# A recurrent attention with two expert layers: the order of stores, lists, gathers and weight loads at the stage borders

**Profile.** One profiled execution on the slowest core, in us unless ns is written; L12 is line 12 of the kernel. 1 busy time (PEld: TensorE's weight loads), 2 busy tenths in 40 slices (PEclk: granted clock), 3 DMA queues, 4 the chain that ended last, 5 costly groups with the idle time before them and its releaser, 6 DMA issues.

```text
span 765.3 us, 16153 instructions
## 1 busy us (share of the span) xinstructions
PE 655.7 (86%) x4921; PEld 615.8 (80%) x4921; DVE 500.8 (65%) x1172; ACT 404.3 (53%) x749; POOL 285.0 (37%) x315
## 2 busy tenths in 40 slices
PE   1599899999898774899999999999943987999992
PEld 1486779897888674899999999999943987999992
DVE  5686889998888446356584585665524756677770
ACT  7685888796755320355473564654420544355540
POOL 4503133552234303332544536423235244255532
PEclk9899999999999976899999999999986999999997
DMA  8504522635222602351534524424302354565630
GB/s 267 187 27 142 177 55 86 180 116 155 61 48 87 198 22 66 126 169 67 193 114 143 195 86 172 141 93 171 103 34 100 96 167 140 182 207 199 211 96 21
DMA packets 68580, 97.61 MB, mean 128 GB/s; under 512 B 28194, under 2 KB 51244, under 8 KB 68524
## 3 DMA queue, kind: packets, MB, share of 16 engines
q1 hardware_dynamic: 58028, 82.06, 33.1%
q0 software_dynamic: 10496, 14.84, 6.1%
HBM read 86.79 MB, written 21.04 MB: 141 GB/s over the span
## 4 chain that ended last, share of the span: by engine, by line
PE 71%; DVE 7%; issue 7%; DMA 6%; ACT 4%; SPq 2%; POOL 1%; POOLq 0%; DVEq 0%; ACTq 0%
PE bank L2258 8%; PE bank L2260 7%; PE bank L2259 7%; PE bank L2275 5%; PE bank L2277 4%; PE bank L2276 4%; PE bank L1911 4%; PE bank L1925 3%; PE bank L1943 3%; PE bank L2291 3%; PE bank L2293 3%; PE bank L2292 3%; PE bank L2308 3%; PE bank L1961 2%; DMA x_a<-ysb 2%
## 5 line engine op out<-in xcount | busy, mean ns | idle before, releaser
L2258 PE MATMUL bank<-xh,w1h 128*128 128x256 f32 (+4 forms) x384 | 123.0, 320 | 10.4 <-issue 4.8
L1106 ACT ACTIVATE hh<-bank 128x256 fp32r<-128x256 f32 (+5 forms) x128 | 56.2, 439 | 134.3 <-PE bank L2260 134.3
L2259 PE MATMUL bank<-xh,w1l 128*128 128x256 f32 (+4 forms) x384 | 121.4, 316 | 0.0
L2260 PE MATMUL bank<-xl,w1h 128*128 128x256 f32 (+4 forms) x384 | 121.3, 316 | 0.0
L1655 DVE SCALAR_TENSOR_TENSOR hl<-bank,hh 128x256 fp32r<-128x256 f32 (+5 forms) x128 | 63.0, 492 | 54.4 <-ACT hh L1106 48.5
L711 POOL DMA_INDIRECT out<-yg,idx_o x64 | 67.3, 1051 | 78.5 <-DVE yg L1716 45.9
L2258 PEld LDWEIGHTS bank<-xh,w1h 128*128 128x128 f32 x384 | 74.1, 193 | 14.0 <-issue 13.8
L612 POOL TENSOR_TENSOR qk_t<-qk_t,ep 128x384 f32<-128x384 f32 x24 | 27.4, 1140 | 129.4 <-DMA qk_t<-in_qk 69.9
L2259 PEld LDWEIGHTS bank<-xh,w1l 128*128 128x128 f32 x384 | 74.2, 193 | 0.2
L2260 PEld LDWEIGHTS bank<-xl,w1h 128*128 128x128 f32 x384 | 74.0, 193 | 0.2
L1374 DVE TENSOR_TENSOR w2l<-raw,w2h 128x384 fp32r<-128x384 f32 x128 | 70.9, 554 | 1.0
(11 more groups left out here) (234 smaller groups left out, 1632.9 us busy)
## 6 DMA issues: line engine op xcount, KB each, us to landing
raw<-in_moe_w SPq DMA_DIRECT2D x32, 1536.0 KB, 6.9
a_t<-in_a SPq DMA_DIRECT2D x24, 384.0 KB, 4.9
qk_t<-in_qk SPq DMA_DIRECT2D x24, 384.0 KB, 4.7
x_a<-ysb SPq DMA_DIRECT2D x24, 196.0 KB, 3.7
vt<-in_v SPq DMA_DIRECT2D x24, 192.0 KB, 3.5
list<-nobody SPq DMA_DIRECT2D x2, 1536.0 KB, 10.9
out<-yg,idx_o POOLq DMA_INDIRECT x64, 2.6
xg<-x_a,idx_g POOLq DMA_INDIRECT x32, 5.3
```

Source lines behind the costliest of these rows:

```text
L1106: a_.activation(hh[:, f, 0:n], U[f % 3][:, 0:n], ACT.Relu).then_inc(s_hh[m], 1)
L2258: t.matmul(U[f % 3][:, 0:n], wh, xh[:, k_, 0:n], start=k_ == 0, stop=False)
L2259: t.matmul(U[f % 3][:, 0:n], wl, xh[:, k_, 0:n], start=False, stop=False)
L2260: i = t.matmul(U[f % 3][:, 0:n], wh, xl[:, k_, 0:n], start=False, stop=k_ == KC - 1)
```

**Timings so far.**

- median of 3 runs: 769.24 us (767.23 to 770.14)
- the profiled execution's own time, its span: 766.89 us, 765.3 us
- busy: TensorE, VectorE, ScalarE, GpSimd: 86%, 65%, 53%, 37%
- the chain that ended last: TensorE, VectorE, issue, DMA: 71%, 7%, 7%, 6%
- TensorE waiting for the addresses `idx_g` (filler behind them): 27.0 us in 2 waits
- TensorE waiting for `ysb` of VectorE: 11.7 us in 3 waits

**Computes.**

```python
# attention: for each of 4 x 8 heads, 768 steps, head width 48
S_re, S_im = (new_re + kv, new_im)          # decaying, turning state
y[:, :, t] = einsum('bhd,bhde->bhe', q[:, :, t], S_re)
# layer 0: 3072 tokens x 384, 8 experts, F = 1024
expert_idx = argmax(xn @ en.T / tau)
out[mask] = gate_w[mask, None] * (relu(x[mask] @ w1[e]) @ w2[e])
# layer 1: the same shapes; tokens with x @ w_skip <= 0 pass through
e_idx = argmax(xc @ w_gate)
out[do_compute] = xc + gate_w * (relu(xc[mask] @ w1[e]) @ w2[e])
```

**Patch.**

- SyncE: the store of row tile 16 goes ahead of the first weights; the last two decay transfers (`decay_out(5)`, `decay_in(5)`) are dropped; the stores of 20 to 23 are put in order. The weights of expert 1 of each layer wait for the first slot's gathers.
- The last chunk computes no new state (`state`, `state_sum`, `decay` of 20 to 23).
- A slot's gathers signal in two parts, the first 3 of 4 in layer 0 and the first 2 in layer 1; `rows_in` waits for the second part only where it comes to those tiles.
- `scatter` in layer 0 sends rows 0 and 1 as each is ready, then the lists, then rows 2 and 3.
- GpSimd's multiplications of pieces 2 and 3 wait for VectorE's products of pieces 0 and 1. TensorE's first filler begins at an earlier semaphore and has 52 transposes for 14.

```diff
+    FIRST = (3, 2)
@@ load_w
                     if e == 1:
                         sp.wait_ge(s_tab, m + 1)
+                        sp.wait_ge(s_xg[m], 16 * FIRST[m])
+                        sp.wait_ge(s_xg_more[m], 16 * (TJ - FIRST[m]))
@@ order on SyncE
-            decay_out(5)
...
-            decay_in(5)
+            row_out(16)
             first_weights()
-            row_out(16)
+            row_out(20)
+            row_out(21)
+            row_out(22)
             row_out(23)
-            row_out(21)
-            row_out(20)
-            row_out(22)
@@ decayed
+                if c == 0 and b >= 2:
+                    pool.wait_ge(s_prod, b - 1)
@@ gather
-                ....then_inc(s_xg[m], 16)
+                ....then_inc((s_xg if j < FIRST[m] else s_xg_more)[m], 16)
@@ scatter, layer 0
-                        pool.wait_ge(s_row, s + 1)
-                        for j in range(TJ):
-                            rows_back(j, s, par)
+                        pool.wait_ge(s_row0, s + 1)
+                        rows_back(0, s, par)
+                        pool.wait_ge(s_row1, s + 1)
+                        rows_back(1, s, par)
                         pool.wait_ge(s_empty, 33)
                         pool.wait_ge(s_send, s + 1)
                         for j in range(TJ):
                             g.indirect_dma_start(list_of[1], ...)
+                        pool.wait_ge(s_row, s + 1)
+                        rows_back(2, s, par)
+                        rows_back(3, s, par)
@@ VectorE, last chunk: state_sum(20..23) and decay(20..23) left out
@@ VectorE, results
-                    scaled(0)
+                    scaled(0).then_inc(s_row0, 1)
...
-                    scaled(1)
+                    scaled(1).then_inc(s_row1, 1)
@@ TensorE, rank
-                pe.wait_ge(s_added, NT if last else B * c + b + 3)
+                pe.wait_ge(s_added, min(B * c + b + (4 if last else 3), NT - B))
@@ TensorE
-            pe.wait_ge(s_lm, 1)
-            keep_busy(T[1], 14)
+            pe.wait_ge(s_w, 1)
+            keep_busy(T[1], 52)
@@ TensorE, last chunk: state(20..23) left out
@@ rows_in
-                    pe.wait_ge(s_xg[m], s * 64 + 64)
+                    pe.wait_ge(s_xg[m], s * (16 * FIRST[m]) + 16 * FIRST[m])
...
+                                        if k_ == 0 and j == FIRST[m]:
+                                            pe.wait_ge(s_xg_more[m], s * (16 * (TJ - FIRST[m])) + 16 * (TJ - FIRST[m]))
```

More of the change, by code:

```diff
@@ L288, in build @@
         s_xg = layer("s_xg")
+        s_xg_more = layer("s_xg_more")
         s_rows = layer("s_rows")
@@ L312, in build @@
         s_row = sem("s_row")
+        s_row0 = sem("s_row0")
+        s_row1 = sem("s_row1")
         s_sqa = sem("s_sqa")
@@ L693, in gather @@
                         g.indirect_dma_start(xg[:, par, j, 0:wide], None, rows, bass.IndirectOffsetOnAxis(idx_g[:, s, j, 0:1], 0),
-                                             bounds_check=N - 1, oob_is_err=False).then_inc(s_xg[m], 16)
+                                             bounds_check=N - 1, oob_is_err=False).then_inc((s_xg if j < FIRST[m] else s_xg_more)[m], 16)
                 def next_gather(s, par):
@@ L1112, in norm @@
                 def norm(s, par):
-                    act.wait_ge(s_xg[m], s * 64 + 64)
+                    act.wait_ge(s_xg[m], s * (16 * FIRST[m]) + 16 * FIRST[m])
+                    act.wait_ge(s_xg_more[m], s * (16 * (TJ - FIRST[m])) + 16 * (TJ - FIRST[m]))
                     for j in range(TJ):
@@ L1556, in _ @@
             masked(20)
-            state_sum(20)
             rows(19)
@@ L1563, in _ @@
             rows(20)
-            decay(20)
-            state_sum(21)
             masked(22)
             rows(21)
-            decay(21)
-            state_sum(22)
             pick(5, 0)
-            decay(22)
             masked(23)
@@ L1574, in _ @@
             place(5, 0)
-            state_sum(23)
             rows(23)
             pick(5, 2)
-            decay(23)
             place(5, 2)
@@ L1664, in ids @@
                     dve.wait_ge(s_free[m], s + 1)
-                    dve.wait_ge(s_xg[m], s * 64 + 64)
+                    dve.wait_ge(s_xg[m], s * (16 * FIRST[m]) + 16 * FIRST[m])
+                    dve.wait_ge(s_xg_more[m], s * (16 * (TJ - FIRST[m])) + 16 * (TJ - FIRST[m]))
                     if m == 0:
@@ L2180, in _ @@
             transposes(21, 0)
-            state(20)
             transposes(21, 1)
@@ L2190, in _ @@
             transposes(23, 0)
-            state(21)
             outputs(21)
@@ L2194, in _ @@
             router_row(21)
-            state(22)
             transposes(23, 1)
@@ L2201, in _ @@
             outputs(23)
-            state(23)
             router_row(23)
```

**Effect.** The kernel now needs 2.8% less time.

The changed kernel took 747.7 us (median of 4 runs, 746.51 to 750.05) against 769.69 us before: ratio 0.972, 95% interval 0.9682 to 0.9759, so 18.5 to 24.5 us less. Parts are therefore read from stretches inside the traces, and wholes from the medians.

A forecast was written before the change was run, and what follows sets the result against it. TensorE is nearly always busy in the two layers, so the time must come from stretches where it waits. Terms 12 + 2.3 + 3 + 0.5, near 18 us, take 769.2 to 751 us, range 743 to 759.

The forecast's parts named there:

- The end of the attention: Row 20 written near 262, ScalarE's chain restarting about 9 us sooner, dropped state products 3 us more: gain 12 us.
- The start of layer 0: TensorE's 2.49 us wait for the gathers shrinks: three gathers awaited, no weight load beside them; gain 2.3 us.
- Between the layers: From layer 0 to layer 1, addresses arrive some 4 us earlier; TensorE loses its 2.08 us data wait; gain 3 us.
- a little of the time before it: Between the layers, time ahead of TensorE's 2.08 us data wait, expected to be saved too, within the 3 us gain.
- The start of the kernel: GpSimd off VectorE's first products gains about 1 us; 52 filler transposes cost up to 1 us; net 0.5 us.
- The way to a slower kernel, weights too late: Held-back weight loads reach ScalarE too late in both layers, attention's end gains nothing: near 775 us; slower 0.03.

**Why the prediction was right, and where its terms were off.**

Forecast were 751 us, 18 us less, in a range of 743 to 759; measured were 747.7 us, 22 less. The main cause is the place of one store in SyncE's queue. In the kernel before, the store of row tile 16 stood behind 3 MB of weights; VectorE could not overwrite its buffer with row 20 before it had landed, and idled 11.08 us, TensorE behind it 9.36 us. With that store alone moved ahead of the weights the kernel took 758.23 us, 11.4 less than before; put back behind them in the changed kernel it took 755.71 us, 8.0 more.

- **The end of the attention, forecast 12 us: right, in size and in cause.** The last rank matmul comes 12.0 us earlier (281.9 against 293.9 us); TensorE's router product of row tile 20, ahead of the wait, came 0.6 us earlier already, so 11.4 us are of this stretch. It was forecast that ScalarE's wait for the weights would hold the chain next, near 267 us; it did, until 264.7. The split had 9 us for the store and 3 for the dropped state products. The stretch from that router product to the last rank matmul fell from 34.1 to 26.0 us with the store alone moved, and to 22.7 in the changed kernel: 8.1 and 3.3.
- **The start of layer 0, forecast 2.3 us: right.** From the last rank matmul to the first gathered rows it took 15.4 to 15.6 us in all six kernels run with the split signals and the later weight load, and 17.9 to 18.8 us in the three without: 2.4 us between the changed kernel and the one before. The two parts were not run apart.
- **Between the layers, forecast 3 us: too high.** The stretch over this border averaged 75.6 us in the three kernels with the old order and 74.0 us in the six with the new: 1.6 us. The step that failed is "a little of the time before it". The lists were early enough, but the filler started 2.2 us behind VectorE's tables in both kernels, so nothing ahead of the filler was gained, only the wait of 2.08 us behind it, and not all of that.
- **The start of the kernel, forecast net 0.5 us: too low at its place, open at the end.** Holding GpSimd back makes VectorE's first two products 0.95 us long in place of 1.74 and two of its foldings together 1.42 in place of 2.23. The first state product comes 3.6 us earlier than in the kernel before, but 1.2 us of this was there before the hold could act: VectorE's first product of inputs began at 10.44 us in place of 11.62, and over nine traces it began anywhere from 10.44 to 11.80, whatever the kernel. From there to the first state product it took 21.1 us in both kernels traced with the hold, and 23.5 us in the kernel before and four others without it: 2.4 us. (Of the last two without it, the one with 52 fillers took 24.5 us, so 1.0 more, which is the price that the forecast gave for them; the one with the idle instructions took 22.6.) In the traces this lead does not last: a router product of TensorE that stands at 110.76 us in the kernel before stands at 110.93 in the changed one. Without the hold the median was 750.54 us, 2.8 more, but the ratios' intervals overlap (0.9723 to 0.9779, 0.9682 to 0.9759). So that the hold gains anything at the end is likely and not shown. As long as GpSimd is not held back, the 38 additional fillers bring nothing: with 14 of them, and the code's length kept by idle instructions, the kernel took 750.38 us.
- **What was not forecast: the length of the code.** Dropping the state products alone gave 2.0 us by the median, which is not clear of noise, though the stretch that holds them became 4.6 us shorter; a wait of 2.09 us had appeared ahead of layer 0's first weight product. With 14 fillers in place of 52, and without the hold, the changed kernel waited 3.36 us there and took 754.66 us; with idle instructions in the fillers' stead, 1.01 us and 750.38 us. So 38 fillers, priced in the forecast at up to 1 us of loss, prevent a loss of about 4 us (4.3 by the medians, 4.0 in the traces from the first gathered rows to the next slot's). Against the kernel before this is no gain, since it waited 0.18 us at this place; it is why the gain of the dropped work was kept.
- **The way to a slower kernel, weights too late: did not happen.** The wait of the weight products of layer 1 for `w1l` is 4.8 us before and after, and the stretches of layer 0 do not show another.

Followed through the two profiled executions, TensorE's lead over the kernel before is 0.6 us at the router product of row tile 20, grows by 11.4 us to the last rank matmul and by 2.4 to the first gathered rows, loses 0.3 us in layer 0, and gains 1.4 us over the border and 1.4 in layer 1: 16.9 us, the difference of the two spans. No term of the forecast had the part in layer 1. Its second slot took 20.3 us in place of 21.8, and the rows of the windows view for 7 us of it differ in the clock (window, length, then busy time of TensorE, its loads, VectorE, ScalarE and GpSimd, granted clock, DMA share, GB/s), first before, then after:

```profile
616.00:623.00 7.00, 7.00 (x50) 7.00 (x50) 3.40 (x8) 3.07 (x10) 5.48 (x7) 0.79 0.58 209
```

```profile
600.40:607.40 7.00, 7.00 (x60) 7.00 (x60) 4.58 (x12) 4.14 (x12) 5.52 (x6) 1.00 0.57 206
```

Its second and third slot together took 44.1 us before and 44.2 with the store alone moved, and 42.3 to 43.1 in the seven other kernels; what decides this is open.

The medians are 22.0 us apart, 5.1 more than the traces. The profiled execution of the changed kernel lay 2.4 us above its median and that of the kernel before 2.8 below, and the mean granted clock goes with it: 0.946 against 0.952 to 0.955 in the other three of the changed kernel, 0.947 against 0.934 to 0.947 in 17 others of the kernel before, the slowest of which took 773.62 us at 0.936. With the store alone moved the clock was 0.946 to 0.953, with it put back in the changed kernel 0.940 to 0.949. So a higher clock goes with the store ahead of the weights; how much of the gain it carries was not measured apart. One place where executions differ lies in the midst of the attention. These are the rows of the changed kernel there, then of the kernel before:

```profile
86.00:94.00 8.00, 6.53 (x63) 5.93 (x62) 6.07 (x15) 5.22 (x5) 2.58 (x2) 0.79 1.03 323
```

```profile
86.00:94.00 8.00, 6.01 (x71) 5.37 (x68) 6.01 (x15) 6.82 (x8) 1.96 (x2) 1.00 0.99 325
```

In both TensorE had two waits for `vt` between 84 and 114 us, of 1.5 and 1.5 us in the changed kernel and of 1.4 and 1.2 before; only in the changed one did the clock fall. From one router product to the next its lead went from 1.7 us (86.42 against 88.15) to 0.1 (98.06 against 98.16), of which the longer waits explain 0.4 at most.

**What to carry to other kernels.**

Where one queue carries small stores and large loads, ask of each store which buffer it holds and who writes that buffer next: a store of 0.2 MB behind 3 MB of weights held two engines for 10 us here, and moving one line gave 11.4 of 22 us. Before crediting dropped work, look for a wait named "issue" at the entry of a later loop, since shorter code ahead of it cost about as much here as the dropped work saved (a wait of 2.09 us); idle instructions in the place of what was dropped show whether it is the code's length. Where two engines slow each other, try holding back the one whose result is needed later: it gave 2.4 us at its place here, and how much of that reaches the end has to be measured.

**What the runs showed of the hardware.**

- **The length of code ahead of a loop.** The idle time ahead of the first weight product, at the entry of layer 0's loop, was 0.18 us or none in the two kernels that execute 4921 matmuls, and 1.0 to 1.1 us, a wait for data, in the changed kernel (4895), two others of its length and one padded to it. With 38 matmuls and their loads fewer it was 2.09 us in one kernel and 3.36 in another, and with half of these made up by idle instructions 3.00. The Trainium skill, page "Runtime: NRT & Kernel Launch", section "Instruction fetch mechanics", says that instructions are fetched in blocks in sequence and that a taken branch to a block not yet there has to wait for it. This agrees with the runs; that it is this fetch which ends the wait no trace here shows, since the profile says only "issue", and how long the code has to be was not measured.
- **VectorE beside GpSimd.** Two float32 products of 128x768 took 1.74 us each while GpSimd multiplied, and 0.95 us with GpSimd held back. The Trainium skill, page "SBUF — State Buffer", section "SBUF: two separate sides", says that an operation of VectorE with two inputs there and one of GpSimd that reads there exclude each other. The trace agrees: the slower products are 0.8 us longer, near one GpSimd multiplication of 1.0 us, and GpSimd's own took 1.3 to 1.7 us beside them in place of 1.0.
- **Waits in the source are not instructions one for one.** By the page's count 76 successive waits added 38 instructions (16065 against 16027), and 152 added 76 (16103).
